# Weight splitting with two raw buffers, row sums of squares turned and summed by VectorE, and new places for the attention's steps

**Trace summary.** The page is one execution under the profiler, slowest core; times in us unless marked ns, Lnnn a source line. Parts: engine busy times, 40 slices in busy tenths (PEclk is TensorE's granted clock), DMA queues, the critical chain, the costliest instruction groups (busy, mean ns, idle before and its releaser), DMA issues.

```text
span 1350.2 us, 21882 instructions
## 1 busy us (share of the span) xinstructions
PE 1306.6 (97%) x8602; PEld 1093.9 (81%) x8602; DVE 890.7 (66%) x1135; ACT 501.5 (37%) x871; POOL 310.4 (23%) x324
## 2 busy tenths in 40 slices
PE   9999899887999999799999999999999999999999
PEld 7768778676878979788888889888888888888887
DVE  5547665746666744587786865766776686678666
ACT  5355565645565555344444441301120120022100
POOL 0226465655656544000000021100200010020000
PEclk9989999998999999899999999999999999999999
DMA  9697767666666469736345459755455434545401
GB/s 356 229 330 262 246 221 249 211 207 212 223 196 203 166 222 392 264 128 205 108 150 172 183 210 350 258 169 178 150 188 165 146 110 171 172 147 175 131 1 63
DMA packets 154709, 267.27 MB, mean 198 GB/s; under 512 B 11376, under 2 KB 74352, under 8 KB 152304
## 3 DMA queue, kind: packets, MB, share of 16 engines
q1 hardware_dynamic: 154608, 265.88, 57.4%
HBM read 186.12 MB, written 79.71 MB: 197 GB/s over the span
## 4 chain that ended last, share of the span: by engine, by line
PE 66%; DMA 3%; DVE 1%; issue 1%; POOL 0%; ACT 0%; SPq 0%; ACTq 0%; POOLq 0%
PE psum L1087 8%; PE psum L1086 8%; PE psum L1085 8%; PE psum L1026 6%; PE psum L1027 6%; PE psum L1028 6%; PE psum L1122 4%; PE psum L1123 4%; PE psum L1124 4%; PE psum L978 2%; PE psum L979 2%; PE psum L980 2%; DMA h_scratch<-h_out 1%; PE psum L925 1%; PE psum L1103 1%
## 5 line engine op out<-in xcount | busy, mean ns | idle before, releaser
L978 PE MATMUL psum<-a_hi,m_hi 128*128 128x288 f32 x768 | 241.1, 314 | 20.8 <-DVE g_s L1668 20.7
L979 PE MATMUL psum<-a_lo,m_hi 128*128 128x288 f32 x768 | 229.2, 298 | 0.0
L980 PE MATMUL psum<-a_hi,m_lo 128*128 128x288 f32 x768 | 228.4, 297 | 0.0
L819 POOL TENSOR_TENSOR h_out<-g_s,v_s 128x288 f32<-128x288 f32 x192 | 172.2, 904 | 142.0 <-ACT v_s L1369 95.2
L978 PEld LDWEIGHTS psum<-a_hi,m_hi 128*128 128x128 f32 x768 | 146.3, 190 | 70.3 <-DVE g_s L1668 45.8
L1668 DVE SCALAR_TENSOR_TENSOR g_s<-g_s,psum 128x288 f32<-128x288 f32 x192 | 85.7, 447 | 154.7 <-ACT g_s L1367 154.3
L1026 PE MATMUL psum<-ring_hi,ow_hi 128*128 128x512 f32 (+1 forms) x420 | 155.8, 371 | 7.4 <-DVE ring_lo L1570 7.4
L1027 PE MATMUL psum<-ring_lo,ow_hi 128*128 128x512 f32 (+1 forms) x420 | 155.7, 371 | 0.0
L1028 PE MATMUL psum<-ring_hi,ow_lo 128*128 128x512 f32 (+1 forms) x420 | 155.6, 371 | 0.0
L1570 DVE TENSOR_TENSOR ring_lo<-quarter,ring_hi 128x1024 fp32r<-128x1024 f32 (+1 forms) x99 | 111.9, 1134 | 60.9 <-ACT ring_hi L1282 60.4
L979 PEld LDWEIGHTS psum<-a_lo,m_hi 128*128 128x128 f32 x768 | 146.7, 191 | 0.7
(11 more groups left out here) (195 smaller groups left out, 2602.1 us busy)
## 6 DMA issues: line engine op xcount, KB each, us to landing
h_scratch<-h_out SPq DMA_DIRECT2D x96, 288.0 KB, 4.2
quarter<-h_scratch SPq DMA_DIRECT2D x14, 1536.0 KB, 7.0
wa_hi<-w_scratch SPq DMA_DIRECT2D x70, 256.0 KB, 4.9
wa_lo<-w_scratch SPq DMA_DIRECT2D x70, 256.0 KB, 5.3
wb_hi<-w_scratch SPq DMA_DIRECT2D x70, 256.0 KB, 2.8
wb_lo<-w_scratch SPq DMA_DIRECT2D x70, 256.0 KB, 3.1
kT<-in_kT SPq DMA_DIRECT2D x8, 1152.0 KB, 7.6
v_sb<-in_v SPq DMA_DIRECT2D x8, 1152.0 KB, 7.9
```

The source lines that it names most:

```text
L819: nc.gpsimd.tensor_tensor(h_out[k % H_BUFS][:, t, :], g_s[n % G_BUFS][:], v_s[n % G_BUFS][:], ALU.mult).then_inc(h_ready, 1)
L978: nc.tensor.matmul(in_ps(n, which), hi, a2_hi[:, t, par, :], start=par == 0, stop=False)
L979: nc.tensor.matmul(in_ps(n, which), hi, a2_lo[:, t, par, :], start=False, stop=False)
L980: last = nc.tensor.matmul(in_ps(n, which), lo, a2_hi[:, t, par, :], start=False, stop=par == 1)
```

**Starting point.**

| | before |
|---|---|
| median of 3 runs | 1350.25 us (1347.06 to 1352.89) |
| profiled execution: its own time, span | 1351.97 us, 1350.2 us |
| TensorE matmul busy | 1306.6 us (97%) |
| VectorE, ScalarE, GpSimd busy | 890.7, 501.5, 310.4 us |
| mean granted TensorE clock | 0.987 |
| slots | about 60 to 540 us |
| out-projection | about 540 to 800 us |

**Task.**

```python
def sm_attn(qq, kk, vv):
    s = scale * np.matmul(qq, kk.transpose(0, 1, 3, 2))
    s = s - np.max(s, axis=-1, keepdims=True)
    a = np.exp(s)
    a = a / (np.sum(a, axis=-1, keepdims=True) + 1e-09)
    return np.matmul(a, vv)
p_packed = sm_attn(p, k, v)
x = sm_attn(q, p_packed, p_packed)          # to 4608 tokens x 512
rms = np.sqrt(np.mean(x * x, axis=-1, keepdims=True) + 1e-06)
xn = x / rms * rms_g
g = xn @ w_gate                             # 512 x 1536
val = xn @ w_val
x = (g * (1.0 / (1.0 + np.exp(-g)))) * val @ w_out    # 1536 x 512
a = x @ w1                                  # 512 x 1024
b = x @ w2
out = (a * b @ w3) @ w_out2                 # 1024 x 1024, 1024 x 512
```

**Change tried.** The jobs get two raw buffers and two buffers of the low half, used in turn, so a job's load waits for the store of the job two before; the rounded half keeps one buffer, and ScalarE and the store queue wait for the store of the job before. Job 0 is loaded in slot 8 instead of 14, and the sum, rounding, subtraction and store come 6, 8 and 9, 9 and 10, and 11 slots after the load instead of 3, 4 and 5, 5 and 6, and 7. The sums of squares were six matmuls against a column of 1/512; now six transposes on TensorE put the rows into two banks, and VectorE sums them there, scales, clips and adds the epsilon in two more steps. The first chain's sum of the out-projection (`y11`) moves to the end of its region, behind the buffers that h is stored from, so its copy in the first tile waits for the last product of the slots (`h_ready`) and no longer for all of h to be in DRAM; the later copies keep that wait. The weights of two of the seven chains (P2, P3) are loaded after the last store of h. The slot numbers of the attention's steps are new.

```diff
-WHEN = {("S1", 0): -47, ("S1", 1): -46, ("AT", 0): -42, ("AT", 1): -40, ("PV", 0): -39, ("PT", 0): -37, ("S2", 0): -33,
-        ("G", 0): -34, ("S2", 1): -23, ("Z", 0): -18, ("Z", 1): -15, ("SS", 0): -12, ("M", 0): -7, ("M", 1): -6,
-        ("M", 2): -4, ("M", 3): -2, ("M", 4): 2, ("M", 5): 3, ("shift1", 0): -45, ("exp1", 0): -43, ("exp1", 1): -43,
...
+WHEN = {("S1", 0): -46, ("S1", 1): -44, ("AT", 0): -41, ("AT", 1): -41, ("PV", 0): -39, ("PT", 0): -38, ("S2", 0): -35,
+        ("G", 0): -34, ("S2", 1): -23, ("Z", 0): -19, ("Z", 1): -14, ("SS", 0): -12, ("M", 0): -9, ("M", 1): -6,
+        ("M", 2): -5, ("M", 3): -3, ("M", 4): -1, ("M", 5): 4, ("shift1", 0): -44, ("exp1", 0): -42, ("exp1", 1): -42,
...
-JOB_FIRST, JOB_SLOTS = 14, 9
-JOB_SUM, JOB_CAST, JOB_SUB, JOB_STORE = 3, (4, 5), (5, 6), 7
+JOB_FIRST, JOB_SLOTS = 8, 9
+JOB_SUM, JOB_CAST, JOB_SUB, JOB_STORE = 6, (8, 9), (9, 10), 11
...
-FIRST_LOADS = (("w", P1), ("h", 0), ("w", P7), ("h", 3), ("h", 1), ("w", P6), ("w", P4), ("h", 2), ("w", P5), ("w", P2), ("w", P3))
+FIRST_LOADS = (("w", P1), ("h", 0), ("w", P7), ("h", 3), ("h", 1), ("w", P6), ("w", P4), ("h", 2), ("w", P5))
...
-            y11, y21, y22, y12 = (at(name, [P, 2, BANK]) for name in ("y11", "y21", "y22", "y12"))
+            y12, y22, y21, y11 = (at(name, [P, 2, BANK]) for name in ("y12", "y22", "y21", "y11"))
...
             def load_job(j):
-                if j:
-                    sp.wait_ge(job_stored, 32 * j)
-                else:
+                raw, flat, loaded = jw_raw[j % 2], jf_raw[j % 2], job_loaded[j % 2]
+                if j > 1:
+                    sp.wait_ge(job_stored, 32 * (j - 1))
+                if j == 0:
                     full(sp, "M", 0, PIECES - 1)
...
             store_h(FC * B - 1)
+            load_ow(P2)
+            load_ow(P3)
             h_in_dram(sp, B - 1)
...
                 if kind == "SS":
                     pe.wait_ge(wsum_ready, 2 * (a + 1))
                     for j in range(NT):
-                        last = nc.tensor.matmul(xy[0][0:TP, j:j + 1], wsum[:].rearrange("p (i j) -> p j i", j=NT)[:, j, :], mean[:],
-                                                start=True, stop=True)
+                        last = nc.tensor.transpose(xy[j // 3][0:TP, j % 3 * P:(j % 3 + 1) * P],
+                                                   wsum[:].rearrange("p (i j) -> p j i", j=NT)[:, j, :], ident[:])
...
             def cast_job(j, part):
+                if j:
+                    act.wait_ge(job_stored, 32 * j)
...
                 if t:
                     act.wait_ge(stored, 16 * t)
+                elif SEQ[pos] == P1:
+
+                    act.wait_ge(h_ready, LAST)
                 else:
                     h_in_dram(act, B - 1)
...
                 if kind == "SS":
                     full(dve, "SS", a, part)
                     if a:
+                        dve.wait_ge(msum_ready, a)
+                    nc.vector.tensor_reduce(ssum[:].rearrange("p (a j) -> p a j", a=2),
+                                            psum[0:TP, bank:bank + 2, 0:3 * P].rearrange("p a (j n) -> p a j n", n=P), AX.X, ALU.add).then_inc(xy_free[bank], 1)
+                    freed(dve, "SS", a, 0)
+                    if a:
                         dve.wait_ge(rr_ready, a)
-                    nc.vector.tensor_scalar(ms[:], psum[0:TP, bank, 0:NT], 0.0, EPS_RMS, ALU.max, ALU.add).then_inc(xy_free[bank], 1)
+                    nc.vector.tensor_scalar(ms[:], ssum[:], 1.0 / DM, 0.0, ALU.mult, ALU.max).then_inc(msum_ready, 1)
+                    dve.wait_ge(msum_ready, a + 1)
+                    nc.vector.tensor_scalar(ms[:], ms[:], EPS_RMS, None, ALU.add).then_inc(ms_ready, 1)
```

More of the change, by code:

```diff
@@ L56 @@
 W_BUFS = 2
-WHEN = {("S1", 0): -47, ("S1", 1): -46, ("AT", 0): -42, ("AT", 1): -40, ("PV", 0): -39, ("PT", 0): -37, ("S2", 0): -33,
[4 rows of a table removed]
-        ("a2_split", 1): 2, ("gain", 0): -15, ("parities", 0): -17, ("parities", 1): -14, ("inverse", 0): -12,
-        ("scale", 0): -6}
[L67 to L71, removed]
+WHEN = {("S1", 0): -46, ("S1", 1): -44, ("AT", 0): -41, ("AT", 1): -41, ("PV", 0): -39, ("PT", 0): -38, ("S2", 0): -35,
[4 rows of a table added]
+        ("a2_split", 1): 2, ("gain", 0): -15, ("parities", 0): -15, ("parities", 1): -13, ("inverse", 0): -12,
+        ("scale", 0): -6}
+WHEN_SECOND = {("AT", 0): 0, ("AT", 1): 0, ("sums1", 0): 0, ("PV", 0): 0, ("PT", 0): 0, ("S2", 0): 2, ("shift2", 0): 3,
+               ("G", 0): 0, ("exp2", 0): 5, ("sums2", 0): 5, ("inner", 0): 6, ("norm2", 0): 7, ("S2", 1): 7, ("Z", 0): 12,
+               ("shift2", 1): 8, ("exp2", 1): 10, ("sums2", 1): 10, ("norm2", 1): 11, ("Z", 1): 13, ("SS", 0): 15,
+               ("gain", 0): 5, ("parities", 0): 12, ("parities", 1): 14, ("inverse", 0): 15, ("scale", 0): 20}
+WHEN_FIRST = {("M", 2): 0, ("M", 3): 0, ("M", 4): 2, ("M", 5): 4}
 KINDS = ("AT", "PV", "PT", "S1", "S2", "G", "Z", "SS", "M")
@@ L93 @@
 AHEAD = (LAST - 4, LAST - 2)
-FIRST_LOADS = (("w", P1), ("h", 0), ("w", P7), ("h", 3), ("h", 1), ("w", P6), ("w", P4), ("h", 2), ("w", P5), ("w", P2), ("w", P3))
-OW_ORDER = {P1: 0, P7: 1, P6: 2, P4: 3, P5: 4, P2: 4, P3: 4}
+FIRST_LOADS = (("w", P1), ("h", 0), ("w", P7), ("h", 3), ("h", 1), ("w", P6), ("w", P4), ("h", 2), ("w", P5))
+OW_ORDER = {P1: 0, P7: 1, P6: 2, P4: 3, P5: 3, P2: 4, P3: 4}
 X_ORDER = (P1, P7, P6, P4, P5, P2, P3)
@@ L153, in job_loads @@
 def job_loads(j):
-    return 4 * min(j + 1, JOBS_WO + JOBS_W12) + max(0, j + 1 - JOBS_WO - JOBS_W12)
+    return sum(4 if i < JOBS_WO + JOBS_W12 else 1 for i in range(j % 2, j + 1, 2))
 def pair_units(g):
@@ L180, in build @@
         ident = const("ident", [P, P])
-        mask = const("mask", [P, P])
-        mean = const("mean", [P, 1])
+        ssum = const("ssum", [TP, NT])
         neg_half = const("neg_half", [TP, NT])
@@ L191, in build, with raw_and_lo @@
         ms, rr = const("ms", [TP, NT]), const("rr", [TP, NT])
+        def raw_and_lo(stack, name, shape):
+            with ExitStack() as st:
+                raw = alloc(st)(f"{name}_raw", shape)
+            return raw, alloc(stack)(f"{name}_lo", shape, F32R)
         with ExitStack() as st:
@@ L209, in build @@
             r_sb = at("r_sb", [P, S])
+            mask = at("mask", [P, P])
             a2T = at("a2T", [P, 2, 2, HALF])
[L212 to L216, removed]
+            jw_raw, jw_lo, jf_raw, jf_lo = [None] * 2, [None] * 2, [None] * 2, [None] * 2
+            with ExitStack() as st2:
+                jf_raw[1], jf_lo[1] = raw_and_lo(st2, "jf1", [P, 3, DM])
+            jw_raw[1], jw_lo[1] = raw_and_lo(st, "jw1", [P, Q, 2 * P])
         with ExitStack() as st:
-            jw_raw, jw_lo = raw_and_lo(st, "jw", [P, Q, 2 * P])
+            jw_raw[0], jw_lo[0] = raw_and_lo(st, "jw0", [P, Q, 2 * P])
             jw_hi = alloc(st)("jw_hi", [P, Q, 2 * P], F32R)
         with ExitStack() as st:
-            jf_raw, jf_lo = raw_and_lo(st, "jf", [P, 3, DM])
+            jf_raw[0], jf_lo[0] = raw_and_lo(st, "jf0", [P, 3, DM])
             alloc(st)("jf_below", [P, Q * 2 * P - 3 * DM])
@@ L376, in build @@
         gram_ready = sem("gram_ready")
-        ppg_ready = sem("ppg_ready")
+        ppg_ready, msum_ready = sem("ppg_ready"), sem("msum_ready")
         max2_ready, d2_ready, e2_ready, sum2_ready = sem("max2_ready"), sem("d2_ready"), sem("e2_ready"), sem("sum2_ready")
         den2_ready, rden2_ready, a2_ready, a2T_ready = sem("den2_ready"), sem("rden2_ready"), sem("a2_ready"), sem("a2T_ready")
-        wsum_ready, rr_ready = sem("wsum_ready"), sem("rr_ready")
+        wsum_ready, ms_ready, rr_ready = sem("wsum_ready"), sem("ms_ready"), sem("rr_ready")
         r_stored, r_loaded = sem("r_stored"), sem("r_loaded")
@@ L386, in build @@
         h_stored = [sem(f"h_stored{i}") for i in range(H_BUFS)]
-        job_loaded, job_sum_ready, job_hi_ready = sem("job_loaded"), sem("job_sum_ready"), sem("job_hi_ready")
+        job_loaded, job_sum_ready, job_hi_ready = [sem(f"job_loaded{i}") for i in range(2)], sem("job_sum_ready"), sem("job_hi_ready")
         job_lo_ready, job_stored = sem("job_lo_ready"), sem("job_stored")
@@ L535, in load_job @@
                     for (k, d), i in (((0, 0), P1), ((0, 1), P7), ((1, 0), P2), ((1, 1), P4)):
-                        sp.dma_start(jw_raw[:, i, :], wo_v[:, KH * k + j, 2 * P * d:2 * P * (d + 1)]).then_inc(job_loaded, 16)
+                        sp.dma_start(raw[:, i, :], wo_v[:, KH * k + j, 2 * P * d:2 * P * (d + 1)]).then_inc(loaded, 16)
                 elif j < JOBS_WO + JOBS_W12:
@@ L539, in load_job @@
                     for part, i in enumerate((P1, P7, P2, P4)):
-                        sp.dma_start(jw_raw[:, i, :].rearrange("p (c n) -> p c n", c=2), w12[p, part][:, which]).then_inc(job_loaded, 16)
+                        sp.dma_start(raw[:, i, :].rearrange("p (c n) -> p c n", c=2), w12[p, part][:, which]).then_inc(loaded, 16)
                 else:
```

(36 more changed lines are left out.)

**After the run.** The edit saved 4.0% of the run time.

The changed kernel takes 1296.16 us (median; 1295.43 to 1297.89) against 1349.78 us before in the same runs: a ratio of 0.960, 95% interval 0.958 to 0.963, or 53.6 us less. The prediction had the direction, but said 1324 us with 1308 as its lowest.

A forecast was written before the change was run, and what follows sets the result against it. The prediction took TensorE, busy for 97% of the span, as the bound. It summed 8 us (out-projection start), 7 us (sums of squares) and 11 us (slots) to 26 us, so 1324 us, range 1308 to 1341 us.

The forecast's parts named there:

- TensorE sets the end: Whole kernel: TensorE is busy 97% of the span; gains come only from its idle time, lower clock or less work.
- The jobs would give back 11 us of the 20.7 us: Slots: TensorE waits 20.7 us for the gate's product in 12 places; 11 us counted as gain, little for the clock.
- The halving of 20.7: Slots: only 11 us counted of TensorE's 20.7 us wait for the gate's product.
- Loads six slots ahead of their sums end the waits: Slots: ends nearly all of ScalarE's 46.9 us before job casts and GpSimd's 32.9 us for their loads.
- The attention's new places matter: Slots: attention waits move with new places; as risk, products stall some 2 us more a batch, clock drops; slower 0.05.
- The sums of squares give 7 us: Sums of squares in eight batches: transposes replace matmul records of 1.88 us a batch, saving 0.9 us each, 7 us in all.
- The 1.0 us for six transposes: Sums of squares: six transposes should take about 1.0 us a batch, from four attention transposes taking 0.66 us.
- VectorE's sum of 0.95 us: Sums of squares: VectorE's added sum, estimated under 1 us a batch, lies beside TensorE's work.
- The first copy's wait is worth 8 us: Start of the out-projection: first chain's copy no longer waits for the 11.39 us store of h; 8 of 9 us lost.

**Why the time fell by 53.6 us, and where the prediction went wrong.**

The main cause is the weight jobs. Before, a job's weights were summed by GpSimd three slots after their load was due, and the load itself waited until the store of the job before had landed. GpSimd and ScalarE take their work in order, so the slots' products and tanhs stood behind the job. With two raw buffers and the jobs' new slot numbers (the sums six slots after the load), and nothing else changed that bears on time, the kernel before went from 1352.6 to 1315.0 us (ratio 0.974, 0.970 to 0.978); the slots alone went from 471.1 to 436.9 us. With the jobs alone put back in the changed kernel the time was 1353.1 us: all of the gain was lost.

Point by point:

- *TensorE sets the end, so only its idle time, its clock and its own work count.* Right. Its idle time went from 44 to 9.6 us of the span, its mean granted clock from 0.987 to 0.996, and the 10.5 us of work that the new sums took from it showed in full.
- *The jobs would give back 11 us of the 20.7 us that TensorE waits for the gate's product, with little for the clock.* This is the term that failed, by a factor of three: the jobs alone measured 37.6 us (1352.6 less 1315.0), 34 us of it in the slots. The halving of 20.7 rested on nothing in the profile, and the prediction itself said that nearly all of the waits behind the jobs would end. Eight stretches that hold 20.2 of the 20.7 us also held GpSimd waiting for a job's load, or ScalarE for the fused weight's; with the jobs alone changed 1.3 us were left. And 20.7 us was not the whole bill. TensorE waited another 10.3 us in the slots at steps of the attention, which the prediction put down to the attention's places. Of these, 6.6 us were waits for ScalarE that stood in or right behind its waits for a job, and they went with the jobs alone, under the old places. Together the waits of TensorE in the slots fell by some 25 us. The other 9 of the 34 us are known only by subtraction, as lower clock and shorter gaps: before, the granted clock had dipped to 0.91, 0.91, 0.88 and 0.95 in four stretches of 20 us in or right behind such stalls, parts of them at the lower level of 1.2 GHz; with the jobs alone changed every stretch of 20 us from 80 to 500 us shows 1.00, all of it at 2.4 GHz. The dips in these four stretches cost 7 us at most, an estimate from the same means (20 us times 0.09, 0.09, 0.12 and 0.05).
- *Loads six slots ahead of their sums end the waits.* Right, and the second buffer does not do it by itself. With two raw buffers but the old slot numbers the kernel took 1342.1 us, 46 us above the changed one. There the load is free of the store's landing but goes out right behind the store and while it is under way: from its first part going out to its last landing it took 8.5 us (median) against 4.6 before, where three slots of 2.2 us are 6.7 us and six are 13. The Trainium skill says in "DMA: Bandwidth & Descriptors", section "Issuing engines are not separate DMA queues", that DMAs started by ScalarE, SyncE or GpSimd run on the same 16 DMA engines and interleave. The longer landings of the load's parts, 5.3 us against 2.8, agree with that, though no run took the store away to show it alone. All the slot numbers were put back together, so the distance from load to sum was not tried apart from that of sum to rounding, or from the earlier first job. The second buffer is still what makes the distance possible: with nine slots between jobs and a store eleven slots after its load, a job's load goes out before the store of the job ahead.
- *The attention's new places matter.* Predicted as a risk, and worth nothing that can be told from noise here: with the old ones the time was 1297.0 against 1296.2 us. The jobs' worth does depend on what is around them: put back in the changed kernel the old jobs cost 57 us, taken from the kernel before they gave 37.6 us. The places, the sums and the out-projection's start all differ between the two. The out-projection took 258.2 us in the first, so the extra loss lies in the slots; why was not isolated.
- *The sums of squares give 7 us.* The mechanism was right and the size was small: put back alone, they cost 10.5 us. The 1.88 us a batch for the old ones was right (1.89 us from their first matmul to the next one of the slots). The 1.0 us for six transposes was too much: they hold TensorE for 0.58 us. It was scaled from four transposes of 0.66 us, which had stood behind a wait and were counted to the end of the last record. VectorE's sum of 0.95 us lies beside TensorE's work, as forecast. In "TensorE: Matmul & The Clock Gate", section "Part 4: PE-mode transpose", the Trainium skill gives about 275 ns for a 128x128 transpose inside a kernel. The record here, of 128x96 in float32, lasts 272 ns, but six in a row hold TensorE for 0.58 us, so the record is not the cost.
- *The first copy's wait is worth 8 us.* The place and nearly the size were right (the out-projection fell from 268.3 to 258.3 us), the part of the change was not. With that wait put back the time rose by only 2.0 us and the out-projection took 259.6 us. Most of the gain comes from the weights of two chains that are now loaded behind the last store of h: with them, that store landed in 4.2 us instead of 11.4, and the copy's wait fell from 9.1 to 1.9 us. Whether the copy's new wait would have done as much without them was not tried.

The parts come near the whole but do not meet it: 37.6 us for the jobs, 10.5 for the sums, about 10 for the out-projection and 1 for the places are 59 us, each against its own runs of the other kernel, where 53.6 us were measured. From the other end, the kernel before with the jobs alone is 18.9 us above the changed one, where sums, out-projection and places are some 21.

**What to carry to other kernels.**

A wait that stands in the middle of an engine's ordered work is charged to whatever comes behind it: before halving such a row, go through its stretches and see whether the same late load stands behind each, and look for its other victims among the waits that have other names. When a load is freed from a store by a second buffer, move its user further away too, since the load now goes out while that store is under way and lands later. Price a group of small matmuls by the time from its first start to the start of the matmul behind it (here 1.89 and 0.58 us), not by the length of its records.

**What the runs showed of the hardware that was not expected.**

Six float32 matmuls with a single moving column show twelve weight loads and twelve matmul records and hold TensorE for 1.89 us, while six transposes of the same rows, with a moving operand of 128 columns, show six of each and take 0.58 us. One column instead of 128 did not make up for twice the records; what makes a product two records and a transpose one is not shown here. The parts of a job's load, 128 KB each, landed in 2.8 us (median) when the load went out behind the landing of a store of 1.8 MB and in 5.3 us when it did not wait for it, and SyncE took 1.1 to 1.2 us instead of 0.43 to send out each. The last store of h landed in 11.4 us with 3 MB of weight loads sent out in the 7 us ahead of it, and in 4.2 us with these loads behind it. And the clock followed the waits: a granted clock of 0.88 to 0.95 stood before in stretches in or right behind TensorE's stalls of 3.9 and 6.9 us for the gate's product and of 3.4 us for an attention step of ScalarE's, and 1.00 in all stretches from 80 us on in the changed kernel, where TensorE had no such stall.
